# Filled pauses, a new order of engines up to the first tile's feed-forward part, and two thirds of the normalised rows turned by VectorE and DMA

### Which function is being tuned?

```python
def _attn_ref(q, k, v, mem_k, mem_v):            # (4, 8, 768, 64), 8 memory tokens
    chunk, left_ctx, right_ctx = (32, 16, 8)
    for c in range(nc):
        k_full = np.concatenate([mem_k, k[:, :, l_start:r_end]], axis=2)
        v_full = np.concatenate([mem_v, v[:, :, l_start:r_end]], axis=2)
        a = softmax(scale * np.matmul(q_c, k_full.transpose(0, 1, 3, 2)))
        out[:, :, c_start:c_end] = np.matmul(a, v_full)

def _moe_ref(x, w_val, conv_w, w_out):           # x: (4, 768, 512)
    gate = sigmoid(sum(conv_w[k] * xp[:, k:k + S, :] for k in range(5)))
    return gate * (x @ w_val) @ w_out

def _moe2_ref(x, g_ln, w_ch1, w_ch2):            # 512 -> 2048 -> 512
    xn = (x - mu) / np.sqrt(var + 1e-06) * g_ln
    return x + np.maximum(xn @ w_ch1, 0.0) @ w_ch2
```

### What does the change do?

Up to the first tile's feed-forward part:

- TensorE multiplies ones (`keep_busy`, and small ones in `step_on`) between the attention steps of the start.
- The first value blocks and W_val pieces are issued earlier, the fourth unit's queries and keys later. ScalarE splits W_out after it has rounded the three first x blocks, and VectorE scales the third unit's probabilities.
- The first tile's moments are read from PSUM. Its first block is normalised by ScalarE, and its transposes stand right behind the projection, with other work between them. The first `up` is made in three passes, high parts first.
- The split of W2 runs one block ahead.

From the third tile on, two of the three normalised blocks (`TURNED = 2`) are not transposed by TensorE. VectorE transposes them in 32x32 squares, four DMAs write the squares to their places in HBM in runs of 32 numbers, one DMA loads the block back, and ScalarE and VectorE split it from SBUF.

Declarations of the buffers and semaphores are left out here, and empty lines.

```diff
@@ -68,7 +68,7 @@
 def transposes_at(t):
     b = SUB * (t + 1)
     both = (0, 1)
-    first = {0: (b + 1, both), 3: (b + 2, both), 8: (b + 3, (0,)), 9: (b + 3, (1,))} if t == 0 else {2: (b + 3, both)}
+    first = {1: (b + 1, both), 3: (b + 2, both), 8: (b + 3, (0,)), 9: (b + 3, (1,))} if t == 0 else {2: (b + 3, both)}
     return first | {12: (b + 4, (0,)), 13: (b + 4, (1,)), 14: (b + 5, both)}
@@ -97,11 +97,16 @@
-W1_AT = {0: 2, 1: 2, 2: 1, 3: 2, 4: 1, 9: 1, 10: 2, 11: 1}
+TURNED = 2
+PUT_AT, GET_AT = {12: 0, 13: 1}, {13: 0, 14: 1}
+W1_AT = {0: 1, 1: 2, 2: 1, 3: 2, 4: 2, 8: 1, 9: 2, 10: 1}
 assert EARLY + sum(W1_AT.values()) == PIECES
-def build(nc, q_t, k_t, v_first, v_w, w_val, w_out, w_1, w_2, conv_t, g_t, ident_in, w2_kept, out):
+def build(nc, q_t, k_t, v_first, v_w, w_val, w_out, w_1, w_2, conv_t, g_t, ident_in, w2_kept, xt_kept, out):
     ctx = ExitStack()
     with ctx:
         def sb(name, shape, dt=F32):
@@ -197,10 +204,10 @@
         def scores_of(U):
-            return (z if U == 1 else accs if U == SUB else scores)[:, 0:2, :]
+            return (z if U == 1 else scores)[:, :, :]
         def first_t_bank(U):
-            return acc[U] if U < SUB else z[:, 0, :]
+            return acc[U] if U < SUB else scores[:, 0, :]
         def pv_first_at(U, i, hp):
@@ -238,15 +245,25 @@
             return m1[:, :] if n > 0 else acc[s]
         def y_source(n, s):
-            return y[n % 2][:, s, :] if n > 0 or s < SUB - 1 else acc[s]
+            return y[n % 2][:, s, :] if n > 0 else acc[s]
         def xt_bank(n, s):
             if n == 0:
-                return [z[:, 1, :], z[:, 0, :], acc[0]][s]
+                return [z[:, 0, :], z[:, 1, :], acc[0]][s]
             return [m1[:, :], scores[:, 0, :], scores[:, 1, :]][s]
+        def turned(s):
+            return stage[:, s, :]
+        def xt_source(n, s):
+            return stage[:, TURNED + s, :] if n > 1 and s < TURNED else xt_bank(n, s)
+        def xt_transposed(n):
+            return SUB * min(n, 2) + (SUB - TURNED) * max(n - 2, 0)
         def stage_of(n):
-            return n % STAGE if n < EARLY else n % SUB
+            return (n + RING) % STAGE if n < EARLY else (n + 2) % SUB
         def uses_before(n):
             return sum(stage_of(m) == stage_of(n) for m in range(n))
@@ -362,10 +383,29 @@
                     sp.wait_ge(w2_out[J % RING], 16 * NB // RING)
                     sp.dma_start(w2[J % RING][:].bitcast(F32), w2_kept[J % NB]).then_inc(w2_in[J % RING], 16)
+            def put_blocks(n, s):
+                sp.wait_ge(turn_done[s], n - 1)
+                wait(sp, xt_in[s], 16 * (n - 3))
+                kept = xt_kept[n % 2, s].rearrange("(b f) k (a r) -> a f k b r", b=4, a=4)
+                for a in range(4):
+                    rows = slice(a * CHUNK, (a + 1) * CHUNK)
+                    sp.dma_start(kept[a], turned(s)[rows, :].rearrange("f (k b r) -> f k b r", b=4, r=CHUNK)).then_inc(
+                        xt_out[s], 16)
+            def get_blocks(n, s):
+                sp.wait_ge(xt_out[s], 16 * 4 * (n - 1))
+                wait(sp, xtlo_done, SUB * (n - 1) + s + 1 if n > 2 else 0)
+                sp.dma_start(stage[:, TURNED + s, :], xt_kept[n % 2, s].rearrange("p k n -> p (k n)")).then_inc(
+                    xt_in[s], 16)
             def store(t):
                 for s in range(SUB):
                     sp.wait_ge(acc_free, SUB * t + s + 1)
                     sp.dma_start(out[t * SUB + s], y[t % 2][:, s, :]).then_inc(y_out[t % 2], 16)
+            def landed(n):
+                sp.wait_ge(raw_in[stage_of(n)], 16 * (uses_before(n) + 1))
             load_qk(0)
@@ -373,35 +413,37 @@
             sp.wait_ge(qk_in[0], 32)
             load_qk(2)
             sp.dma_start(ident[:], ident_in).then_inc(ident_here, 16)
+            load_v(0)
             sp.wait_ge(qk_in[1], 32)
-            load_v(0)
             load_piece(0)
+            load_piece(1)
             sp.wait_ge(qk_in[2], 32)
             load_v(1)
-            load_piece(1)
+            load_piece(2)
             sp.wait_ge(v_in[0], 16)
-            load_piece(2)
+            load_v(2)
             load_piece(3)
             sp.dma_start(conv[:], conv_t).then_inc(conv_here, 16)
             sp.dma_start(g_ln[:], g_t).then_inc(gain_here, 16)
-            sp.wait_ge(raw_in[1], 16)
-            load_v(2)
-            load_qk(3)
-            sp.wait_ge(raw_in[3], 16)
-            for n in range(KB, 2 * KB):
+            sp.wait_ge(v_in[1], 16)
+            load_piece(KB)
+            landed(3)
+            load_piece(KB + 1)
+            for n in range(KB + 2, EARLY):
+                landed(n - 2)
                 load_piece(n)
-            for n in range(2 * KB, EARLY - 1):
-                load_piece(n)
+                if n == EARLY - 3:
+                    load_qk(3)
             load_v(3)
-            load_piece(EARLY - 1)
+            load_piece(EARLY)
+            load_w2_raw(0)
+            load_w2_raw(1)
             load_qk(4)
             load_v(4)
             load_w2_raw(2)
             load_w2_raw(3)
-            for n in range(EARLY, EARLY + SUB):
+            for n in range(EARLY + 1, EARLY + SUB):
                 load_piece(n)
-            load_w2_raw(0)
-            load_w2_raw(1)
             load_qk(5)
             load_v(5)
             load_qk(6)
@@ -423,6 +465,10 @@
                         load_qk(U + 2)
                     if s == 0 and t > 0:
                         store(t - 1)
+                    if 1 < t + 1 < NT and s in PUT_AT:
+                        put_blocks(t + 1, PUT_AT[s])
+                    if 1 < t + 1 < NT and s in GET_AT:
+                        get_blocks(t + 1, GET_AT[s])
                 if t == 0:
                     keep_w2(NB - 1)
             store(NT - 1)
@@ -443,9 +489,11 @@
                 pe.wait_ge(qk_in[home(U)], 32 * loads_at_home(U))
                 if U == SUB:
-                    pe.wait_ge(first_t_done, 2)
-                else:
+                    pe.wait_ge(h_done, SUB)
+                if U > 0:
                     wait(pe, sub_done, U if U > 2 and not right(U) else U - 1)
+                if U == FIRST:
+                    pe.wait_ge(first_t_done, FIRST)
                 base = cols_of(U).start
                 for hh in range(HH):
                     for c in range(CPU):
@@ -462,7 +510,7 @@
                 if U == 0:
                     pe.wait_ge(ident_here, 16)
                 if U == SUB:
-                    pe.wait_ge(gate_done, KB)
+                    pe.wait_ge(h_done, KB)
                 for i in range(HH):
                     cols = slice(i * P, (i + 1) * P)
                     last = pe.transpose(first_t_bank(U)[:, cols],
@@ -544,7 +592,6 @@
                 lo_wait(pe, KB + k)
                 if k == 0:
-                    pe.wait_ge(sub_done, SUB + 1)
                     pe.wait_ge(first_t_done, SUB)
                 rows = slice(s * P, (s + 1) * P)
                 last = three(y_bank(0, s), (h_hi[:, k, rows], h_lo[:, k, rows]), [w[:, k, :] for w in wo],
@@ -568,10 +615,8 @@
                 pe.wait_ge(xn_done, SUB * n + s + 1)
                 if n == 0:
-                    if s == 0:
+                    if s < 2:
                         pe.wait_ge(gate_done, KB)
-                    elif s == 1:
-                        pe.wait_ge(first_t_done, FIRST)
                     else:
                         pe.wait_ge(yout_done, 1)
                 elif s == 0:
@@ -594,6 +639,23 @@
                     cols = slice(j * P, (j + 1) * P)
                     last = three(z[:, j % 2, 0:TILE], [w[:, k, cols] for w in w1], (xt_hi[:, k, :], xt_lo[:, k, :]),
                                  k == 0, k == KB - 1)
+                last.then_inc(ch1_done, 1)
+            def up_first():
+                pe.wait_ge(xthi_done, SUB)
+                pe.wait_ge(xtlo_done, 1)
+                cols, dst = slice(0, P), z[:, 0, 0:TILE]
+                pe.wait_ge(w_hi_done, EARLY)
+                for k in range(KB):
+                    pe.matmul(dst, w1[0][:, k, cols], xt_hi[:, k, :], start=k == 0, stop=False)
+                pe.wait_ge(xtlo_done, SUB)
+                for k in range(KB):
+                    pe.matmul(dst, w1[0][:, k, cols], xt_lo[:, k, :], start=False, stop=False)
+                lo_wait(pe, EARLY - 1)
+                for k in range(KB):
+                    last = pe.matmul(dst, w1[1][:, k, cols], xt_hi[:, k, :], start=False, stop=k == KB - 1)
                 last.then_inc(ch1_done, 1)
             def down(t, j):
@@ -623,36 +685,53 @@
                 for _ in range(count):
                     pe.matmul(m1[:, :], ones[:, 0:P], ones[:, P:P + 512], start=True, stop=True)
+            def step_on(count):
+                ones = h_hi[:, :, :].rearrange("p k n -> p (k n)")
+                for _ in range(count):
+                    pe.matmul(m1[0:CHUNK, 0:CHUNK], ones[0:CHUNK, 0:CHUNK], ones[0:CHUNK, P:P + CHUNK], start=True, stop=True)
```

(145 more changed lines are left out.)

### What does the profiler show before the change?

The page is one execution under the profiler, slowest core; times in us unless marked ns, Lnnn a source line. Parts: engine busy times, 40 slices in busy tenths (PEclk is TensorE's granted clock), DMA queues, the critical chain, the costliest instruction groups (busy, mean ns, idle before and its releaser), DMA issues.

```text
span 755.8 us, 14115 instructions
## 1 busy us (share of the span) xinstructions
PE 739.2 (98%) x5915; PEld 664.1 (88%) x5915; DVE 381.1 (50%) x780; ACT 220.8 (29%) x396; POOL 155.3 (21%) x148
## 2 busy tenths in 40 slices
PE   6889999999999999999999999999999999999998
PEld 4868898899888998889988999889998989989997
DVE  5766864755356544666347652565634735123111
ACT  3766453223312323123222231213222222112110
POOL 4758445211121012110111101201011101100000
PEclk8799999999999999999999999999999999999999
DMA  7946944572244621555234632436223432224341
GB/s 234 300 135 209 329 152 169 168 250 91 85 161 140 202 86 69 184 162 170 85 119 141 202 139 84 155 119 215 87 82 105 154 112 84 86 103 160 112 139 70
DMA packets 37870, 110.56 MB, mean 146 GB/s; under 512 B 4528, under 2 KB 4656, under 8 KB 37808
## 3 DMA queue, kind: packets, MB, share of 16 engines
q1 hardware_dynamic: 37808, 109.67, 43.5%
HBM read 94.97 MB, written 14.68 MB: 145 GB/s over the span
## 4 chain that ended last, share of the span: by engine, by line
PE 94%; DMA 3%; DVE 1%; ACT 1%; issue 1%; POOL 1%; SPq 0%; DVEq 0%; POOLq 0%
PE acc L436 12%; PE acc L438 12%; PE acc L437 12%; PE z L436 12%; PE z L438 12%; PE z L437 12%; PE m L436 5%; PE m L438 5%; PE m L437 5%; PE m L506 2%; PE scores L454 2%; DMA v<-in_v_first 1%; PE scores L583 1%; PE scores L506 1%; DMA k<-in_k_t 1%
## 5 line engine op out<-in xcount | busy, mean ns | idle before, releaser
L962 DVE SCALAR_TENSOR_TENSOR hid_lo<-z,hid_hi 128x384 fp32r<-128x384 f32 x128 | 71.3, 557 | 275.5 <-ACT hid_hi L759 274.6
L436 PE MATMUL z<-xt_hi,w_hi 128*128 128x384 f32 x512 | 173.5, 339 | 0.9 <-DVE xt_lo L957 0.6
L438 PE MATMUL z<-xt_hi,w_lo 128*128 128x384 f32 x512 | 172.3, 336 | 0.0
L437 PE MATMUL z<-xt_lo,w_hi 128*128 128x384 f32 x512 | 172.1, 336 | 0.0
L759 ACT ACTIVATE hid_hi<-z 128x384 fp32r<-128x384 f32 x128 | 62.8, 490 | 349.5 <-PE z L438 349.5
L436 PE MATMUL acc<-w,hid_hi 128*128 128x512 f32 x384 | 152.8, 398 | 2.3 <-issue 2.3
L438 PE MATMUL acc<-w,hid_lo 128*128 128x512 f32 x384 | 151.6, 395 | 0.0
L437 PE MATMUL acc<-w,hid_hi 128*128 128x512 f32 x384 | 151.3, 394 | 0.0
L436 PEld LDWEIGHTS z<-xt_hi,w_hi 128*128 128x128 f32 x512 | 96.2, 188 | 7.5 <-DVE xt_lo L957 0.8
L437 PEld LDWEIGHTS z<-xt_lo,w_hi 128*128 128x128 f32 x512 | 96.2, 188 | 5.3
L438 PEld LDWEIGHTS z<-xt_hi,w_lo 128*128 128x128 f32 x512 | 96.2, 188 | 0.0
(11 more groups left out here) (140 smaller groups left out, 804.8 us busy)
## 6 DMA issues: line engine op xcount, KB each, us to landing
w<-w_kept SPq DMA_DIRECT2D x112, 512.0 KB, 3.3
k<-in_k_t SPq DMA_DIRECT2D x23, 384.0 KB, 6.4
w_kept<-w SPq DMA_DIRECT2D x16, 512.0 KB, 5.1
v<-in_v_w SPq DMA_DIRECT2D x20, 384.0 KB, 5.0
out_y<-y SPq DMA_DIRECT2D x24, 256.0 KB, 4.4
q<-in_q_t SPq DMA_DIRECT2D x23, 256.0 KB, 5.3
stage<-in_w SPq DMA_DIRECT2D x18, 256.0 KB, 5.0
y<-in_w SPq DMA_DIRECT2D x14, 256.0 KB, 4.5
```

The costliest lines, as they stand in the source:

```text
L436: pe.matmul(dst, sh, mh, start=first, stop=False)
L437: pe.matmul(dst, sh, ml, start=False, stop=False)
L438: return pe.matmul(dst, sl, mh, start=False, stop=last)
L962: dve.scalar_tensor_tensor(hid_lo[j % 2][:], z[:, j % 2, 0:TILE], 0.0, hid_hi[j % 2][:].bitcast(F32), ALU.max, ALU.subtract).then_inc(hidl ...
```

### What were the times without the change?

| what | before |
| --- | --- |
| time, median of 3 runs | 758.16 us (757.15 to 758.23) |
| time of the profiled execution | 757.58 us |
| span of the profiled execution | 755.8 us |
| TensorE (PE) busy | 739.2 us, 98% of the span |
| VectorE (DVE), ScalarE (ACT), GpSimd (POOL) busy | 381.1, 220.8, 155.3 us |
| mean granted TensorE clock | 0.989 |
| share of TensorE in the chain that ended last | 94% (DMA 3%) |
| DMA packets; under 512 B | 37870; 4528 |
| a 512 KB load of the kept W2, issue to landing | 3.3 us |
| a 256 KB store of the output, issue to landing | 4.4 us |

### What happened to the run time?

Slower: a run takes 0.57% more time than it did.

The changed kernel takes 762.30 us, median of 4 runs (761.75 to 763.67), beside 758.07 us for the kernel before (757.15 to 758.23). The ratio is 1.0057 with a 95% interval of 1.0039 to 1.0074, so it is slower by about 0.6%. The profiled execution has a span of 760.3 us, against 755.8 us.

The account below looks back on a forecast made before the run. The prediction took TensorE, busy 98% of the span, to bound the kernel. Its terms, 5.4 + 3.5 + 0.5 + 2 - 0.5 = 10.9 us saved, gave 747.3 us, range 742.5 to 753 us.

Parts of the forecast that it names:

- the tiles': At the ends of six tiles: eight transposes fewer on TensorE in each, 48 in all, saving about 5.4 us.
- the start's: Mostly in the first 60 us: gains from earlier rounded x, granted clock and a closed pause, less delay by ones.
- an earlier x: In the start: rounded x no longer waits behind W_out pieces and the first value block comes earlier, 3.5 us.
- the clock: In the windows from 10 and 20 us: ones hold TensorE at full speed, under 1 us, counted as 0.5 us.
- the pause before the first down product: Between projection and first down product: TensorE paused 2.3 us in the window from 55 us; 2 us back.
- the products of ones: In the start: the ones may delay some work, a loss of 0.5 us.
- The wait for W_out: In the start: ScalarE sat 3.30 us before W_out pieces ahead of the rounded x; the new order removes it.
- The price of a transpose: At a tile's end: each TensorE transpose takes about 0.11 us.
- the blocks are back before the tile's last step is over: At a tile's end: turned blocks have about two steps, some 11 us, to return; a 512 KB load takes 3.3 us.
- The rival that the prediction named: Short-run writes over 10 us, turned blocks 3 us late in six tiles or W2 loads held up: 766 us; slower 0.10.

### Why was the prediction wrong?

The forecast was 747.3 us, 10.9 us faster than before; the change made the kernel 4.2 us slower. Below, a tile's steps are the time from its first hidden block to its last, and a way is the time from there to the next tile's first hidden block. The main cause is that the steps of tiles 1 to 7, for which the forecast's sum had no term, grew by 5.36 us in all (554.68 to 560.04 us): 2.5 us because the buffers of the normalised rows moved by 64 bytes, and 2.8 us in two pauses in which TensorE waited for code. The two terms of the sum that failed are the tiles' (2.3 us in place of 5.4) and the start's (nothing in place of 5.5). Point by point:

1. **Buffers moved by 64 bytes, 2.5 us, not foreseen.** Two new buffers of one number per partition stand ahead of the normalised rows and hidden blocks and push these up by 64 bytes. The twelve products of normalised rows for most hidden blocks then take 2.12 us in place of 2.08 or 2.09 us, in every tile. With the two buffers declared last, and nothing else changed, the steps of the tiles without a pause were those of before again, the steps of tiles 1 to 7 fell by 2.5 us, and the kernel took 758.86 us, a ratio to the kernel before of 1.0014 in place of 1.0057.
2. **Pauses for code in the tiles, 2.8 us, not foreseen.** TensorE's 12,107 traced instructions came in 47 packets of 16 KB, 258 to a packet. It stands still with nothing to wait for four times at the edge of such a packet, or page, twice in the start and once each in tiles 1 and 4. Counted through the trace from 0, the instructions that resume are numbers 449, 961, 4289 and 8641, apart by 2, 13 and 17 times 256, and each resumes 2.2 to 2.4 us after a packet of the instruction queue has begun (201.67 to 203.88 us in tile 1). There the edge before, number 4033, is passed at 201.09 us, so the next page was ready 2.8 us later; but in a run of short value and score matmuls TensorE was through with the 256 instructions by 202.56 us. The kernel before has the same runs, but no such pause in its tiles. With 24 more small products ahead, which move all later code by 48 instructions, the two pauses went and the steps of tiles 1 and 4 lost 2.84 us. The Trainium skill, "Runtime: NRT & Kernel Launch", section "Instruction fetch mechanics", has refills in 16 KiB blocks of 256 instructions, which the packets here agree with; it calls the cost of crossing a block mostly hidden, and here 0.6 to 2.3 us stood open at four of 47.
3. **The start: 3.5 us were counted for an earlier x, 0.5 us for the clock and 2 us for the pause before the first down product, less 0.5 us for the products of ones; the first hidden block came 0.47 us later than before, and tile 0's last one 0.85 us later (141.34 us).** The wait for W_out was read rightly and is gone. Two terms failed. The first is the price of the ones. The 60 small ones take 3.38 us and held the first scores back from 4.87 to 7.03 us, which moved the chain of the three units' attention by 2.2 us, not 0.5; behind it came a pause for code of 2.31 us, then a granted clock of 0.72 in the window from 25 us. With 16 in place of 60 the first W_val product began at 22.09 us in place of 26.51 us, 3.4 us earlier than before the change and near the forecast's 3.5, and the kernel took 757.02 us, 4.0 us less than with the 60 and the same later code position. The second is the pause before the first down product. It closed (2.31 us), but TensorE then waited later in tile 0, 1.4 us until VectorE had gated the next tile's values and 0.7 us ahead of an attention product, so that tile 0's steps took 87.19 us in place of 86.81 us; with the 16 ones too they took 87.35 us.
4. **The tiles: 5.4 us were counted for 48 transposes; the ways between tiles gave 2.3 us.** The price of a transpose was right: with one block turned, four fewer of them shortened each way by 0.45 us, 0.11 us each. What failed is the step that the blocks are back before the tile's last step is over. The second block's load is issued about 5 us after VectorE begins to turn the block (318.05 to 322.94 us), because four writes have to be issued (2.60 us) and to land first, and it takes 3.6 to 4.2 us more until ScalarE can start on it, 9.1 us in all in this tile. So a way that could be 6.75 us, the shortest seen in a kernel with two blocks turned, was 6.99 to 7.38 us. In other kernels of this study it reached 8.6 us, longer than with no block turned (7.62 us). With one block turned in place of two, in the kernel with the buffers last, 16 small ones and the moved code, it was 7.16 us or less into each of tiles 2 to 7, and the time fell by 2.0 us to 753.46 us.

The rival that the prediction named, 766 us by blocks that come back 3 us late, had the right place and the wrong size: the wait was 0.1 to 0.4 us in five of six tiles, not 3 us. That the turning as such slows the tiles is ruled out: with no block turned the kernel took 763.05 us, and its steps were as long. The losses add up only in part. With the buffers last, 16 small ones and the moved code, the kernel took 755.47 us, where a sum of the separate gains had given 753; most of the rest stands in the second block's return, which scatters from kernel to kernel. In its two latest returns the four writes took 4.19 us to issue, or the load 5.2 us to land; why there and not in the other tiles was not tried. Nor was it tried how the start's loss divides between the delay by the ones and the pause for code.

### What carries over to other kernels?

When a change moves buffers or the number of instructions, compare the steps that it was not meant to touch before judging the edit: here the address of an operand and the place of the code together cost 5.4 us, more than the 4.3 us that the best kernel of this study gained (753.46 beside 757.71 us). A filler product is free only where the engine would wait in any case (here 60 of them held the first scores back by 2.2 us), so its length has to be set against the arrival that ends the wait, not against the idle time of a busy row. And a round trip through memory that replaces TensorE work pays by the latest block that comes back: one block turned, always in time, beat two, the second at the edge.

### What did the runs show of the hardware?

- Twelve fp32r products whose operand of 384 columns, the normalised rows, lay 64 bytes higher took TensorE longer: 1.912 us from first to last start in nearly all hidden blocks before, 1.945 or 1.907 us after, by the block's place in the tile. Moving the buffers back restored the steps of the tiles. What in the address does it isn't known; no other shift was tried.
- TensorE ran dry of code in runs of short matmuls, for 0.62, 1.10, 1.36 and 2.31 us, always whole multiples of 256 instructions apart. An edit ahead can bring such a pause in or take it out: 48 more instructions removed those of 1.10 and 1.36 us, and with no block turned the one of 1.36 us went as well.
- Sixty products of ones of 32 by 32 took 3.38 us, 56 ns each. With their weight loads they are 120 instructions, nearly half of a page of 256, while the four products of 128 by 512 ahead of them filled 2.08 us with 8. Small fillers use up code faster than they fill time.
